# Low parts of the next quarter's expert weights shared between VectorE and GpSimd

### What is the reference?

```python
y = delta_rule_attention(q, k, v, beta)         # 4 x 8 heads, 768 steps, head size 48
x = y as [3072, 384]
e_idx = argmax(x @ w_gate + modality_bias[modality_id], axis=1)
for e in range(8):
    mask = e_idx == e
    h = np.maximum(x[mask] @ w1[e], 0.0)        # 384 -> 1024
    out[mask] = gate_w[mask, None] * (h @ w2[e])  # 1024 -> 384
h = np.maximum(np.maximum(x @ w1, x @ w2), x @ w3)   # 384 -> 768, moe2
result = h @ w_out                              # 768 -> 384
```

### What was edited?

For quarters 1 to 3, VectorE makes the low part of columns 0 to 447 of each piece, in one operation. GpSimd makes columns 448 to 767, in two operations: it multiplies the raw columns by the scale in place, then subtracts the high part. Each engine has a semaphore of its own, and whoever waited for the one semaphore waits for both. Quarter 0's weights, and those of the dense layer, are split in halves by VectorE as before.

```diff
--- before.py
+++ after.py
@@ -316,7 +316,8 @@
         wss_mm = sem("wss_mm")
         wscale_ok = sem("wscale_ok")
         whigh_ok = sem("whigh_ok")
-        wlow_ok = sem("wlow_ok")
+        wlow_ok = [sem("wlow_ok0"), sem("wlow_ok1")]
+        scaled_ok = sem("scaled_ok")
         xh_ok = sem("xh_ok")
         h_mm = sem("h_mm")
         hh_ok = sem("hh_ok")
@@ -369,6 +370,7 @@
         block = ctx.enter_context(nc.Block())
 
         HALVES = (slice(0, PC // 2), slice(PC // 2, PC))
+        SHARES = (slice(0, 448), slice(448, PC))
 
         def weighed_in(s):
 
@@ -726,7 +728,8 @@
                 qq = n // NSLOT
                 w = wbuf[:, qq % 2, :].bitcast(fp16)
                 e = sp.value_load(eid[0:1, n % NSLOT:n % NSLOT + 1], min_val=0, max_val=E - 1)
-                sp.wait_ge(wlow_ok, 2 * NP * (qq + 1))
+                for x in (0, 1):
+                    sp.wait_ge(wlow_ok[x], NP * (qq + 1))
                 sp.wait_ge(h_mm, n - 2)
                 sp.dma_start(copy_of_w1(n), w[:, bass.ds(e * (4 * PC), 2 * PC)]).then_inc(ws_in[n % 3], 16)
 
@@ -805,6 +808,15 @@
 
             run_attention("POOL", step)
 
+            for qq in range(1, NQ):
+                for i in range(NP):
+                    n = NP * qq + i
+                    pool.wait_ge(wlow_ok[1], n)
+                    pool.wait_ge(whigh_ok, 2 * n + 2)
+                    whole, rest_high = raw(qq, i)[:, SHARES[1]], pair_of(qq, i, 0)[:, SHARES[1]]
+                    nc.gpsimd.tensor_scalar(whole, whole, wscale[qq][:, i:i + 1], None, ALU.mult).then_inc(scaled_ok, 1)
+                    pool.wait_ge(scaled_ok, NP * (qq - 1) + i + 1)
+                    nc.gpsimd.tensor_tensor(pair_of(qq, i, 1)[:, SHARES[1]], whole, rest_high, ALU.subtract).then_inc(wlow_ok[1], 1)
 
             for t in range(NT):
                 c = t // B
@@ -831,7 +843,7 @@
 
                 n = NP * qq + i
                 act.wait_ge(wscale_ok, 4 * (4 * qq + i // 4 + 1))
-                need(act, wlow_ok, 2 * n - 1)
+                need(act, wlow_ok[0], n)
                 if qq == 0:
                     for part in HALVES:
                         nc.scalar.activation(pair_of(qq, i, 0)[:, part], raw(qq, i)[:, part], ACT.Copy,
@@ -946,7 +958,7 @@
             def m2_split_high(i):
 
                 act.wait_ge(wscale_ok, NP * NQ + 6)
-                act.wait_ge(wlow_ok, 2 * (NP * NQ + i) - 1)
+                act.wait_ge(wlow_ok[0], NP * NQ + i)
                 nc.scalar.activation(m2_pair(i, 0), m2_raw(i), ACT.Copy, scale=mscale[:, i // 3:i // 3 + 1]).then_inc(whigh_ok, 2)
 
             def square_row(c, par, b):
@@ -1205,11 +1217,11 @@
             def split_low(qq, i):
 
                 n = NP * qq + i
-                need(dve, wlow_ok, 2 * n)
-                for x, part in enumerate(HALVES):
+                need(dve, wlow_ok[1], n)
+                for x, part in enumerate(SHARES[0:1] if qq else HALVES):
                     dve.wait_ge(whigh_ok, 2 * n + x + 1)
                     nc.vector.scalar_tensor_tensor(pair_of(qq, i, 1)[:, part], raw(qq, i)[:, part], wscale[qq][:, i:i + 1],
-                                                   pair_of(qq, i, 0)[:, part], ALU.mult, ALU.subtract).then_inc(wlow_ok, 1)
+                                                   pair_of(qq, i, 0)[:, part], ALU.mult, ALU.subtract).then_inc(wlow_ok[x], 1)
 
             def weight_scales(qq, b):
 
@@ -1287,7 +1299,8 @@
                 qq = n // NSLOT
                 w = wbuf[:, qq % 2, :].bitcast(fp16)
                 e = dve.value_load(eid[0:1, n % NSLOT:n % NSLOT + 1], min_val=0, max_val=E - 1)
-                dve.wait_ge(wlow_ok, 2 * NP * (qq + 1))
+                for x in (0, 1):
+                    dve.wait_ge(wlow_ok[x], NP * (qq + 1))
                 need(dve, h_mm, n - 2)
                 nc.vector.tensor_copy(copy_of_w1(n), w[:, bass.ds(e * (4 * PC), 2 * PC)]).then_inc(ws_ok, 1)
 
@@ -1322,10 +1335,11 @@
 
                 dve.wait_ge(wscale_ok, NP * NQ + 6)
                 dve.wait_ge(whigh_ok, 2 * (NP * NQ + i + 1))
-                dve.wait_ge(wlow_ok, 2 * (NP * NQ + i))
-                for part in HALVES:
+                for x in (0, 1):
+                    dve.wait_ge(wlow_ok[x], NP * NQ + i)
+                for x, part in enumerate(HALVES):
                     nc.vector.scalar_tensor_tensor(m2_pair(i, 1)[:, part], m2_raw(i)[:, part], mscale[:, i // 3:i // 3 + 1],
-                                                   m2_pair(i, 0)[:, part], ALU.mult, ALU.subtract).then_inc(wlow_ok, 1)
+                                                   m2_pair(i, 0)[:, part], ALU.mult, ALU.subtract).then_inc(wlow_ok[x], 1)
 
             def scale(c, par):
 
...
```

More of the change, by code:

```diff
@@ L1710, in group @@
                         if isinstance(c, int) and c == 0 and f == 0:
-                            pe.wait_ge(wlow_ok, 2 * (NP * NQ + KC * (m + 1)))
+                            for x in (0, 1):
+                                pe.wait_ge(wlow_ok[x], NP * NQ + KC * (m + 1))
                             if m == 2:
@@ L1726, in group @@
                 if isinstance(c, int) and c == 0:
-                    pe.wait_ge(wlow_ok, 2 * (NP * NQ + NM))
+                    for x in (0, 1):
+                        pe.wait_ge(wlow_ok[x], NP * NQ + NM)
                 for b in range(B):
```

### Where does the old version spend its time?

The page is one execution under the profiler, slowest core; times in us unless marked ns, Lnnn a source line. Parts: engine busy times, 40 slices in busy tenths (PEclk is TensorE's granted clock), DMA queues, the critical chain, the costliest instruction groups (busy, mean ns, idle before and its releaser), DMA issues.

```text
span 1001.7 us, 29008 instructions
## 1 busy us (share of the span) xinstructions
PE 898.0 (90%) x10418; PEld 668.0 (67%) x10418; DVE 679.6 (68%) x1658; ACT 485.6 (48%) x1080; POOL 266.5 (27%) x647
## 2 busy tenths in 40 slices
PE   3387999898999898289999999998999999999998
PEld 2276888888898888177777777776545455454544
DVE  5866989798897887778988979877732333333231
ACT  3344677565665655447737648355523232323212
POOL 2624656767777653200000000000101011010000
PEclk9568999899999999689999999999999999999999
DMA  9499787587566550188438357397302010110000
GB/s 187 60 208 257 185 211 151 121 154 136 102 98 133 94 113 18 56 292 278 159 110 269 145 169 274 124 277 285 100 1 64 7 58 22 43 40 23 24 9 31
DMA packets 259699, 127.38 MB, mean 127 GB/s; under 512 B 182992, under 2 KB 248016, under 8 KB 259568
## 3 DMA queue, kind: packets, MB, share of 16 engines
q1 hardware_dynamic: 181264, 73.12, 28.4%
q10 hardware_dynamic: 75232, 43.07, 16.2%
q0 software_dynamic: 3072, 9.44, 2.9%
HBM read 69.63 MB, written 31.59 MB: 101 GB/s over the span
## 4 chain that ended last, share of the span: by engine, by line
PE 54%; DVE 16%; POOL 11%; issue 7%; DMA 4%; DVEq 3%; ACT 3%; SPq 2%; ACTq 0%; POOLq 0%
PE psum L1719 21%; PE psum L1738 7%; PE psum L1654 6%; PE psum L1667 5%; POOL arena L558 3%; POOL arena L555 3%; DVE arena L1211 3%; DVE arena L1149 2%; DVE arena L1292 2%; DMA arena<-keys_of 2%; PE psum L1466 1%; DVE arena L1282 1%; DVE arena L1304 1%; PE psum L1478 1%; PE psum L1533 1%
## 5 line engine op out<-in xcount | busy, mean ns | idle before, releaser
L1719 PE MATMUL psum<-arena 128*128 128x512 f16 x972 | 212.4, 379 | 0.4 <-DVE arena L1355 0.4
L1719 PEld LDWEIGHTS psum<-arena 128*128 128x128 f16 x972 | 95.0, 98 | 112.5 <-DVE arena L1355 0.8
L1654 PE MATMUL psum<-arena 128*128 128x128 f16 x2232 | 146.6, 220 | 11.1 <-DVE arena L1277 3.6
L1654 PEld LDWEIGHTS psum<-arena 128*128 128x128 f16 x2232 | 133.0, 99 | 30.8 <-issue 9.1
L1667 PE MATMUL psum<-arena 128*128 x744 | 141.5, 326 | 3.4 <-DVE arena L1282 3.1
L816 POOL DMA_INDIRECT arena<-y_sorted,arena x24 | 22.8, 949 | 455.6 <-PE psum L1654 282.2
L1403 DVE SCALAR_TENSOR_TENSOR arena<-psum,arena 128x512 f32<-128x512 f32 x36 | 27.0, 751 | 141.7 <-PE psum L1719 141.7
L1667 PEld LDWEIGHTS psum<-arena 128*128 128x128 f16 x744 | 68.3, 98 | 36.4 <-issue 5.6
L1009 ACT ACTIVATE arena<-psum 128x256 f16<-128x256 f32 x124 | 47.3, 381 | 89.2 <-PE psum L1654 88.9
L883 ACT ACTIVATE arena<-psum 128x256 f16<-128x256 f32 x144 | 52.1, 380 | 77.6 <-PE psum L1492 77.2
L1211 DVE SCALAR_TENSOR_TENSOR arena<-arena 128x384 f16<-128x384 f32 x128 | 74.7, 625 | 5.7 <-ACT arena L840 3.4
(11 more groups left out here) (236 smaller groups left out, 1812.4 us busy)
## 6 DMA issues: line engine op xcount, KB each, us to landing
arena<-arena SPq DMA_DIRECT2D x62, 384.0 KB, 3.4
arena<-in_moe_w_dram ACTq DMA_DIRECT2D x57, 384.0 KB, 4.1
arena<-inverses SPq DMA_DIRECT2D x24, 512.0 KB, 6.9
keys_of<-arena SPq DMA_DIRECT2D x48, 128.0 KB, 2.7
arena<-in_moe_w_dram SPq DMA_DIRECT2D x16, 384.0 KB, 5.7
y_sorted<-arena ACTq DMA_DIRECT2D x31, 192.0 KB, 3.4
x_sorted<-arena SPq DMA_DIRECT2D x7, 768.0 KB, 7.6
arena<-in_k_dram SPq DMA_DIRECT2D x24, 192.0 KB, 4.4
```

What stands on the lines that cost most here:

```text
L1654: last = nc.tensor.matmul(psum[:, n % 2, fc * P:fc * P + P], w1[:, at:at + P], xT16[:, s, y, kc * P:kc * P + P], start=(i == 0), stop=(i = ...
L1719: last = nc.tensor.matmul(psum[:, 2 + 3 * (f % 2) + m, :], up_weight(w, m, kc, f), x16[:, par, kc, x, :], start=(i == 0), stop=(i == len(t ...
```

### How fast was the old version?

| | before |
|---|---|
| time, median of 3 runs | 1000.86 us (1000.01 to 1005.04) |
| span of the profiled execution | 1001.7 us |
| TensorE busy | 898.0 us (90%) |
| VectorE busy | 679.6 us (68%) |
| ScalarE busy | 485.6 us (48%) |
| GpSimd busy | 266.5 us (27%) |

### What did the forecast say?

TensorE and VectorE were taken to nearly tie in the expert stage, with TensorE's idle time, 7 us, the most to win. Gains of 3, 0.5 and 0.5 us by quarter made 4 us: 997.0 us, range 992.5 to 1001.5.

### Did it help?

New time over old: 1.0068, so slower.

| | before | after |
|---|---|---|
| time, median | 1001.55 us (7 runs, 998.54 to 1006.05) | 1009.82 us (7 runs, 1006.71 to 1015.38) |
| span of the profiled execution | 1001.7 us | 1006.5 us |
| expert stage in it (first to last start of a matmul of the hidden block) | 431.2 to 708.8, 277.6 us | 428.6 to 713.6, 285.0 us |
| VectorE, GpSimd busy in the whole execution | 679.6, 266.5 us | 667.1, 376.5 us |

The ratio is 1.0068, 95% interval 1.0042 to 1.0093: the kernel became slower, by 0.4 to 0.9%. (The two medians alone lie 8.3 us, 0.83%, apart.) In the profiles of this study the expert stage starts anywhere from 427 to 432 us, with code ahead of it that no run changed. So each experiment gives the length of the expert stage beside the time of the whole kernel.

A forecast was written before the change was run, and what follows sets the result against it.

The forecast's parts named there:

- with the scaling about as much again 1.5 us a piece, under a slot of 2.1 us: Expert stage, GpSimd's 320 columns: subtraction 0.73 us, scaling about the same, 1.5 us a piece, under the 2.1 us slot.
- that wait should be over when it gets there: Expert stage: VectorE's next low part waits for GpSimd's work, but one slot later, so no wait should remain.
- The gain that was forecast: Expert stage: 0.45 us off VectorE in each of 48 slots; 3 us in first quarter, 0.5 in each next two.
- The rival that I named: Expert stage: GpSimd scaling 1.5 us, pair 2.4; 48 slots wait 0.2 us each, 8 to 10 us lost; slower: chance 0.08.

### Why was the prediction wrong?

I forecast 997.0 us, 4 us under the kernel before; the changed kernel takes 1009.82 us, at a ratio of 1.0068 to the kernel before.

**The main cause.** VectorE and GpSimd held each other up when both read SBUF, and that made GpSimd's work on a piece longer than the slot. Its two operations take 2.55 us from one piece to the next. The slots of the second and third quarter took 2.12 and 2.18 us before and take 2.46 now; VectorE's next low part waits for GpSimd (16.5 us in all), ScalarE's next high part for that one (22.1 us). In the first quarter, with 2.64 us a slot, the work fitted: 2.55 us now, nothing lost. Of the 2.55 us, 0.49 are a collision. The scaling takes 1.08 us alone and 1.57 beside VectorE's low part; that operation has both inputs in SBUF, and the end of GpSimd's subtraction lets both start at once. With VectorE's first input taken from PSUM instead and all else as in the change, every scaling took 1.08 us and the expert stage 275.6 us, against 285.0 in the change and 277.6 before.

**The step that failed: "with the scaling about as much again 1.5 us a piece, under a slot of 2.1 us", and hence "that wait should be over when it gets there".** The forecast took GpSimd's two operations on a piece to be over before VectorE needs them. The subtraction was sized well, 0.73 us forecast and 0.79 measured. The scaling, for which I had no row, was set equal to it; alone it takes 1.08 us and in 36 of 48 pieces 1.57 to 1.59. Without the collision, 1.08 + 0.79 us and the handing over would have just fitted, but would not have given the forecast either: with VectorE's input in PSUM, VectorE still waited 7.4 us for GpSimd, and the stage was 2.0 us shorter than before where 4 were forecast, the kernel at 0.9988 (0.9964 to 1.0013).

**What was left out: that the two engines can hold each other up.** The sum treated VectorE and GpSimd as independent. They aren't when VectorE reads two inputs from SBUF and GpSimd reads SBUF too: one of the two is held up, mostly by the larger part of the other's time. With GpSimd's scaling left out, VectorE's 448 columns were the ones held, 1.31 us where they take 0.69 alone: GpSimd had a third of the work and the stage was longer still, 289.6 us. With the same work, but GpSimd held until VectorE's part was done, the stage took 273.6 us: 16.0 us lie in whether the two overlap. VectorE's multiplication over two columns, 0.16 us alone, took 0.63 us beside GpSimd's subtraction and ended with it. With GpSimd only writing at the same moment nothing was stretched, 273.9 us. The Trainium skill states this rule in "SBUF — State Buffer", section "Who interferes with whom": a VectorE instruction with two SBUF inputs contends with a GpSimd instruction that reads SBUF and not with one that only writes. The runs agree in each case: 1.31 us beside the read, 0.69 beside the write.

**The gain that was forecast is real.** I took some 0.45 us off VectorE in each slot to be worth 4 us at the end, 3 of them in the first quarter. VectorE's operation took 0.68 us for 1.15, as said, and in the two runs where GpSimd didn't come in the way (subtracting after VectorE's part; only writing) the stage fell by 4.0 and 3.7 us, the kernel by 0.36% (0.1 to 0.63) and 0.29% (0.07 to 0.5). In the first of them the 15 steps of the first quarter were 2.9 us shorter than before. Both leave the scaling out, so neither does the change's work. The term was right and the cost set against it was wrong.

**The rival that I named came true in size, half in cause.** It said 1009 us, by a scaling of 1.5 us and 2.4 us a piece, with a wait of 0.2 us in every slot; measured were 1.57, 2.55 and 1009.82, with no loss in the first quarter and about 0.3 us a piece in the other two. It had the 1.5 us as the price of GpSimd's operation; a third of the 1.57 us is the collision. So its close number is in part luck. With 0.08 the chance of a kernel slower by over 0.5% was far too low: the forecast stood on a cost for which no row existed, and the slot left it only 0.6 us of slack.

**Not the cause.** The number of waits and semaphores: one wait more took 16.0 us off the stage where GpSimd only subtracts. The kind of operation alone: scaling by a TENSOR_TENSOR took 0.72 us, and the kernel was slower, 1013.89 us, since the collision moved onto VectorE. The number of VectorE's instructions: 768 columns in one operation gave 1004.37 us, no gain.

**What stays open.** No version with all the work beat the kernel before. The nearest let GpSimd start after VectorE's part and gave it 192 columns in the first quarter and 128 later: a stage of 276.7 us against 277.6, and in the whole kernel a ratio of 1.0013 (0.999 to 1.0036), no difference. Also open is what decides which of the two is held. In the change it was GpSimd when VectorE had started 0.05 us or more before it, and VectorE when it started later; with the scaling left out VectorE was held though its recorded start lay 0.03 us ahead of GpSimd's. The condition of two inputs isn't complete either: beside VectorE's copy of a slot's w1, which has one input in SBUF, GpSimd's last subtraction of each quarter took 1.13 us in place of 0.79. No run followed that up.

### What carries over to other kernels?

Before an elementwise operation is moved to GpSimd, look at what VectorE does at that moment: if it reads two inputs from SBUF while GpSimd reads SBUF, one can be held for most of the other's time, and a common release lets them meet nearly every time (46 of 48 pieces here). With a wait on VectorE's part, put GpSimd's reading beside VectorE's operations on PSUM, and check that it then fits before VectorE needs the result: with a third of GpSimd's work that took 16.0 us off the stage, with all of it it added 18.3. An engine that looks idle is free only if the handed-over work, at its slower length, is shorter than the slot that waits for it.

### What did the runs show of the hardware?

- Of two such operations released together, either can be the one that is stretched: GpSimd's scaling starting 0.06 us after VectorE's operation went from 1.08 to 1.57 us, while VectorE kept 0.69; in the run without scaling VectorE's went from 0.69 to 1.31 us with a start recorded 0.03 us before GpSimd's, which kept 0.80.
- On GpSimd and with no collision, multiplying 128x320 fp32 by one number per partition took 1.08 us as a TENSOR_SCALAR and 0.72 us as a TENSOR_TENSOR with the number broadcast; for 192 columns 0.77 and 0.51 us. The form with one tensor input was the slower one.
- VectorE's scale-and-subtract from fp32 to fp16 took 0.60 us for 384 columns at its shortest, 0.68 for 448, 0.82 for 576, 0.88 for 640 and 1.02 for 768; GpSimd's subtraction 0.43 us for 128, 0.55 for 192 and 0.79 for 320.
